# Attention, expert and MLP chain in one kernel: squares moved to ScalarE, waits moved, first routing batch spread over later units

## The chip, the cores and the metric

One core of a Trainium2 chip runs the whole program. The metric is the device time of one execution in microseconds (us); before, the median of three runs is 650.97 us (650.95 to 652.81). One further execution was recorded by the hardware profiler.

## The reference, cut to what matters

```python
# attention: B, H, S, D = 2, 8, 768, 64; 4 sink keys and a window of 128 keys
keep = is_sink | in_window                          # [S, S]
a = softmax(where(keep, q @ k.T / 8, -1e9))
x = (a @ v) laid out as [1536 tokens, 512]
# experts: E, F = 8, 1024; each token goes to one expert
xn = x / (norm(x) + 1e-6); en = emb / (norm(emb) + 1e-6)
logits = xn @ en.T / tau
idx = argmax(logits); gate = softmax(logits)[idx]
y[mask_e] = gate * (relu(x[mask_e] @ w1[e]) @ w2[e])    # for each expert e
# mlp: 512 -> 2048 -> 512
h = y @ w_in
out = maximum(0.01 * h, h) @ w_out                  # all float32
```

## The kernel before, in words

All float32 weights and activations of the experts and the MLP are split into a high and a low part (`hiA`, `loA` and so on), and each product is three matmuls (`three`: high by high, high by low, low by high). ScalarE makes the high part by a copy that rounds, VectorE the low part by a subtraction. Every engine has its own hand-written list of instructions; they meet only at semaphores.

**Attention.** The work is cut into 8 pairs of heads (`PAIRS`) of 6 tiles of 128 tokens, 48 units `u` (`UNITS`), and two units make one of 24 groups `g`. A unit goes through TensorE (`scores`), VectorE (`mask_unit`: mask and scale into `p_sb`), ScalarE (`exp_tile`), TensorE (`transposes`), ScalarE (`copy_pT`) and TensorE (`values`). TensorE's list for unit u is: scores of u+1, transposes of u, values of u-1. Once per pair TensorE makes the values' logits (L789, 14 matmuls), and waits for `mask_done` of the next unit before. Every second unit VectorE runs `group_out`: divides by the denominators into `xc`, stores the logits' share, and (`squares`, L1271 and L1273) squares and sums the group's tokens for their norms. In between ScalarE and VectorE split 16 chunks of the first expert's weights (`weight_high_0`, `weight_low_0`).

**Routing.** It has two batches, one per batch of 768 tokens. The first is interleaved with the units of pairs 4 to 6: the table `routing_at` in VectorE's `banded_path` says after which unit which step of `first_batch` runs, and `RANKS_AT` and `LIST_AT` say where TensorE counts ranks and makes the list. The second (`second_batch`) follows the last unit on all engines, TensorE filling its waits with `keep_busy` transposes whose result nobody reads. VectorE's part ends with the squares of the last two groups, `square_sums` and `slots_of_blocks`. GpSimd gathers the first block of 128 tokens as soon as the list `ids` stands, TensorE transposes it (L1015), ScalarE and VectorE split it (`xT_hi` L686, `xT_lo` L1649), and the first expert matmul (L1019) follows. After `xT_lo` VectorE runs the six steps of `last_block`, which work out the row numbers to which results are scattered.

**Experts.** Blocks of 128 tokens of one expert go one after another (16 here), each gathered and scattered by GpSimd with indirect DMAs. In the first block of an expert ScalarE and VectorE also split the next expert's 16 chunks of weights, in portions that `next_weights(range(...))` places between the block's own steps (`hT_hi` and `hT_lo` of the first half, `xT`, and the second half). TensorE's second product waits for `hT_lo` of its half.

**MLP.** SyncE loads the tokens (`y_in`) and the four 1 MB pieces of `w_out`, each as soon as its part of `raw` is free, and the last one only after the last scatter has landed (`y_stored`). TensorE transposes the tokens, adds the last block straight from `y_sb` (`last_added`, L1076), and then, for each of 3 token blocks and 16 steps f, runs `mlp_hidden` (f+1) and `mlp_out` (f). Between them lie ScalarE `g_sb` (L753), VectorE `g_sb` (L1699), ScalarE `gT_hi` (L756), VectorE `gT_lo` (L1701). In the first token block ScalarE and VectorE also split one chunk of `w_out` per step. Before the first step ScalarE waits for `y_stored`, as `g_sb` and its neighbours lie where `y_sb` lay; VectorE waits for the last gather (`gathered`) before `yT_lo` (L1682).

## Time and profile before

| | |
|---|---|
| runs, median of 3 | 650.97 us (650.95 to 652.81) |
| profiled execution, its own time | 650.19 us |
| its span, first to last instruction | 648.5 us |
| mean granted TensorE clock | 0.992 |
| busy: PE | 612.5 us (94%) |
| busy: PEld | 494.4 us (76%) |
| busy: DVE | 313.0 us (48%) |
| busy: ACT | 292.1 us (45%) |
| busy: POOL | 77.2 us (12%) |
| attention ends (last group's values) | about 147 us |
| experts' first and last matmul | 164 and 368 us |
| MLP's first matmul | 373 us |

PE is TensorE, PEld its weight loads, DVE VectorE, ACT ScalarE, POOL GpSimd, SP SyncE. A busy share is an average over stages with different limits; PE's matmuls are pipelined, so their records overlap, and what counts is where one starts late. "Idle before" and the name behind the arrow say what an instruction waited for last; "issue" is time for which the profile shows no release.

### The profile page before, as it was taken

The page shows a single profiled execution, that of the slowest core. Times are in us where ns is not written, and L with a number is a line of the kernel's source. Part 1 is how long each engine was busy: PE and PEld are TensorE (multiplying, and loading weights), DVE is VectorE, ACT ScalarE, POOL GpSimd, SP SyncE. Part 2 cuts the span into 40 slices and gives each one's busy share as a digit, 9 for nine tenths or more (in the row PEclk, how much of TensorE's full clock was granted, in tenths as well). Part 3 has the DMA queues.
Part 4 walks back from the last instruction along what each step waited for, and adds up shares of the span by engine and source line. Part 5 has one row for each costly group of instructions (what it writes and reads, how often), then busy time and mean ns, then how long its engine had stood idle before and what let it go on. Part 6 is the DMA issues. An engine that isn't in the chain of part 4 may idle for free.

```text
span 648.5 us, 10853 instructions
## 1 busy us (share of the span) xinstructions
PE 612.5 (94%) x3166; PEld 494.4 (76%) x3167; DVE 313.0 (48%) x865; ACT 292.1 (45%) x606; POOL 77.2 (12%) x185
## 2 busy tenths in 40 slices
PE   1999988997999999999999989999999999999997
PEld 0777666776778888887888768888878888788886
DVE  2567688787692253759144743333422222422222
ACT  1566665772593364768254824333432222422222
POOL 4000000000222222233232200000000000000000
PEclk9999999999799999999999989999999999999999
DMA  7256566433395146749526760000110000100001
GB/s 276 100 211 217 203 210 210 174 99 100 99 322 198 49 133 216 274 139 343 187 96 244 235 203 1 0 1 2 71 58 0 0 0 0 65 0 0 0 0 65
DMA packets 38690, 77.83 MB, mean 120 GB/s; under 512 B 3000, under 2 KB 15288, under 8 KB 38144
## 3 DMA queue, kind: packets, MB, share of 16 engines
q1 hardware_dynamic: 35568, 67.37, 29.8%
q0 software_dynamic: 2800, 9.18, 4.2%
q10 hardware_dynamic: 288, 0.88, 0.4%
q8 instruction: 15, 0.25, 0.2%
q14 instruction: 19, 0.16, 0.1%
HBM read 65.36 MB, written 12.06 MB: 119 GB/s over the span
## 4 chain that ended last, share of the span: by engine, by line
PE 52%; issue 24%; POOLq 9%; DVE 7%; DMA 3%; ACT 2%; DVEq 2%; POOL 1%; SPq 0%; ACTq 0%
PE bank L1019 13%; PE bank L1021 13%; PE bank L1020 13%; PE bank L808 3%; PE bank L821 2%; POOLq L536 2%; PE bank L789 2%; PE bank L848 2%; PE bank L849 2%; DVE p_sb L1232 1%; POOLq L521 1%; DMA v_flat<-in_v 1%; DMA tau_f<-in_tau 1%; POOLq L527 1%; PE bank L858 1%
## 5 line engine op out<-in xcount | busy, mean ns | idle before, releaser
L1699 DVE TENSOR_TENSOR g_sb<-g_sb,bank 128x512 f32<-128x512 f32 x48 | 33.0, 687 | 139.5 <-ACT g_sb L753 139.5
L753 ACT ACTIVATE g_sb<-bank 128x512 f32<-128x512 f32 x48 | 28.7, 597 | 144.2 <-PE bank L1021 144.2
L1019 PE MATMUL bank<-hiB,gT_hi 128*128 128x512 f32 x192 | 76.1, 397 | 3.2 <-DVE gT_lo L1701 3.0
L1019 PE MATMUL bank<-yT_hi,hiA 128*128 128x512 f32 x192 | 75.4, 393 | 0.1
L1020 PE MATMUL bank<-loB,gT_hi 128*128 128x512 f32 x192 | 75.4, 392 | 0.0
L1021 PE MATMUL bank<-hiB,gT_lo 128*128 128x512 f32 x192 | 75.2, 392 | 0.0
L1021 PE MATMUL bank<-yT_hi,loA 128*128 128x512 f32 x192 | 74.8, 389 | 0.0
L1020 PE MATMUL bank<-yT_lo,hiA 128*128 128x512 f32 x192 | 74.8, 389 | 0.0
L1635 DVE TENSOR_TENSOR loB<-raw,hiB 128x512 fp32r<-128x512 f32 x80 | 50.9, 685 | 26.9 <-ACT hiB L680 24.8
L591 ACT ACTIVATE p_sb<-p_sb,nmax 128x288 f32<-128x288 f32 (+1 forms) x96 | 43.9, 507 | 13.6 <-DVE nmax L1232 13.2
L680 ACT ACTIVATE hiB<-raw 128x512 fp32r<-128x512 f32 x80 | 45.2, 621 | 10.4 <-issue 6.1
L1701 DVE TENSOR_TENSOR gT_lo<-g_sb,gT_hi 128x512 fp32r<-128x512 f32 x48 | 33.2, 692 | 33.5 <-ACT gT_hi L756 33.5
L808 PE MATMUL bank<-k_sb,q_sb 64*128 64x288 f32 (+1 forms) x192 | 35.1, 442 | 14.3 <-issue 13.0
L1232 DVE CUSTOM_DVE_ANT_0 p_sb<-bank,mask 128x288 f32<-128x288 f32 (+1 forms) x96 | 37.5, 428 | 21.6 <-PE bank L808 17.5
L603 ACT ACTIVATE pT<-bank 128x256 f32<-128x256 f32 (+1 forms) x96 | 33.4, 387 | 32.1 <-PE bank L821 31.6
L1635 DVE TENSOR_TENSOR loA<-raw,hiA 128x512 fp32r<-128x512 f32 x64 | 39.7, 684 | 15.6 <-ACT hiA L680 13.3
L756 ACT ACTIVATE gT_hi<-g_sb 128x512 fp32r<-128x512 f32 x48 | 30.3, 632 | 36.5 <-DVE g_sb L1699 36.5
L1019 PEld LDWEIGHTS bank<-hiB,gT_hi 128*128 128x128 f32 x192 | 36.4, 190 | 12.3 <-DVE gT_lo L1701 4.9
L1644 DVE TENSOR_TENSOR hT_lo<-bank,hT_hi 128x512 fp32r<-128x512 f32 x32 | 22.0, 689 | 45.1 <-ACT hT_hi L714 39.6
L1019 PEld LDWEIGHTS bank<-yT_hi,hiA 128*128 128x128 f32 x192 | 36.1, 188 | 9.1 <-DVE yT_lo L1682 0.9
L1021 PEld LDWEIGHTS bank<-hiB,gT_lo 128*128 128x128 f32 x192 | 36.5, 190 | 7.7
L1020 PEld LDWEIGHTS bank<-loB,gT_hi 128*128 128x128 f32 x192 | 36.5, 190 | 7.4
(232 smaller groups left out, 1189.7 us busy)
## 6 DMA issues: line engine op xcount, KB each, us to landing
raw<-in_w SPq DMA_DIRECT2D x32, 1024.0 KB, 6.2
v_flat<-in_v SPq DMA_DIRECT2D x8, 584.0 KB, 8.3
raw<-in_w_in SPq DMA_DIRECT2D x4, 1024.0 KB, 4.9
raw<-in_w_out SPq DMA_DIRECT2D x4, 1024.0 KB, 8.8
vT_sb<-in_vT SPq DMA_DIRECT2D x8, 448.0 KB, 6.5
k_sb<-in_kT SPq DMA_DIRECT2D x7, 480.0 KB, 4.2
x_tokens<-xc SPq DMA_DIRECT2D x24, 128.0 KB, 1.9
y_in<-y_tokens SPq DMA_DIRECT2D x12, 256.0 KB, 4.2
```

What stands on the lines that cost most here:

```text
L591: act.activation(p, p, ACT.Exp, bias=nmax[:, 2 * (u % 2) + h:2 * (u % 2) + h + 1], scale=-1.0).then_inc(exp_done, 1)
L603: act.activation(pT[2 * (u % 2) + h][:, at], pT_ps[h][:, at], ACT.Copy).then_inc(pT_done, 1)
L680: act.activation(hi_w[:, j * WCH:(j + 1) * WCH], raw[:, j * WCH:(j + 1) * WCH], ACT.Copy).then_inc(whi_done, 1)
L756: act.activation(gT_hi[f % 2][:, :], g_sb[f % 2][:, :], ACT.Copy).then_inc(ghi_done, 1)
L808: pe.matmul(s_ps[2 * (u % 2) + h][:, 0:w], q_sb[n % 2][rows, i * P:(i + 1) * P], k_sb[n % 2][rows, c:c + w], start=True, stop=True).then_i ...
L1019: pe.matmul(ps, lhs_hi, rhs_hi, start=first_, stop=False)
L1020: pe.matmul(ps, lhs_hi, rhs_lo, start=False, stop=False)
L1021: return pe.matmul(ps, lhs_lo, rhs_hi, start=False, stop=last_)
L1232: dve.tensor_tensor_reduce(p_sb[:, g % 2, at, 0:w], s_ps[at][:, 0:w], m[:, 0:w], -SCALE, 3.0e38, ALU.add, ALU.min, nmax[:, at:at + 1]).the ...
L1635: dve.tensor_tensor(lo_w[:, at], raw[:, at], hi_w[:, at].bitcast(F32), ALU.subtract).then_inc(signal, 1)
L1699: dve.tensor_tensor(g_sb[f % 2][:, :], g_sb[f % 2][:, :], g_ps[f % 2][:, :], ALU.max).then_inc(leaky_done, 1)
L1701: dve.tensor_tensor(gT_lo[f % 2][:, :], g_sb[f % 2][:, :], gT_hi[f % 2][:, :].bitcast(F32), ALU.subtract).then_inc(glo_done, 1)
```

## The change

The squares of all groups are made by ScalarE, as activations with an accumulated sum, two units after the group; the sums have a place for each batch. The first routing batch starts one unit later and ends six later, on other units. The squares of the last two groups are out of VectorE's second batch, four of the six steps of `last_block` stand between the steps of `slots_of_blocks`, and the second `square_sums` comes after `xT_lo`. TensorE's last filler has 48 transposes in place of 36. In an expert's first block the portions of `next_weights` have other bounds. Around the start of the MLP three waits stand elsewhere, `last_at` and `y_sb` have other addresses, and it is now `w_out`'s second piece (and all behind it) that waits for the last scatter.

```diff
-RANKS_AT, LIST_AT = UNITS // 2 + 4, UNITS // 2 + 10
+RANKS_AT, LIST_AT = UNITS // 2 + 8, UNITS // 2 + 16
...
-        room_2 = s2("room_2", [P, TB // P * DM], F32)
+        room_2 = s2("room_2", [P, TB // P * DM + TB], F32)
+        last_at = s2("last_at", [P, TB], F32)
         y_sb = s2("y_sb", [P, DM], F32)
-        last_at = s2("last_at", [P, TB], F32)
+        room_3 = s2("room_3", [P, 96], F32)
...
             load_y(0)
-            for piece in range(3):
+            load_w_out(0)
+            sp.wait_ge(split_done[1], 4 * E + AHEAD)
+            sp.wait_ge(y_stored, total * 16 + DMA_AHEAD)
+            src = w_out[4 * P:8 * P, :].rearrange("(c p) f -> p c f", p=P)
+            sp.dma_start(raw[:, 2048:2 * 2048].rearrange("p (c f) -> p c f", c=4), src).then_inc(raw_in[1], 16)
+            for piece in range(2, 4):
                 load_w_out(piece)
-            sp.wait_ge(split_done[3], 4 * E + AHEAD)
-            sp.wait_ge(y_stored, total * 16 + DMA_AHEAD)
...
             norms(1)
-            pool.wait_ge(last_done, 1)
...
+            def squares(g):
+
+                gi, hp = g % 3, g // 3 % HP
+                act.wait_ge(x_done, g + 1)
+                if g > 1:
+                    act.wait_ge(squared, g - 1)
+                for t in range(2):
+                    mm = act.activation(gp[:, (2 * (g % 2) + t) * P:(2 * (g % 2) + t + 1) * P], xc[:, g % XR, t, :], ACT.Square,
+                                        accum_out=ss_all[:, g // (3 * HP), 2 * gi + t, hp:hp + 1])
+                mm.then_inc(squared, 1)
...
+                    if u % 2 == 0 and u > 3:
+                        squares(u // 2 - 2)
                     chunk_after(u)
-                    if u == UNITS // 2 + QT + 4:
+                    if u == UNITS // 2 + 2 * QT + 2:
                         gate_exp(0)
...
             early_places()
+            for g in (GROUPS - 2, GROUPS - 1):
+                squares(g)
             act.wait_ge(table_done, 1)
...
-            act.wait_ge(ss_done, 2)
...
-                        next_weights(range(1, 4))
+                        next_weights(range(1, 3))
...
-                        next_weights(range(4, 6))
+                        next_weights(range(3, 5))
...
-                        next_weights(range(6, 14))
+                        next_weights(range(5, 14))
...
             y_high(0, range(CD), yT0_ps)
-            act.wait_ge(y_stored, total * 16 + DMA_AHEAD)
...
+                    if f == 1:
+                        act.wait_ge(y_stored, total * 16 + DMA_AHEAD)
                     act.wait_ge(g_done, tb * CF2 + f + 1 + AHEAD)
...
-                keep_busy(36, pT_ps[0])
+                keep_busy(48, pT_ps[0])
...
-            def tokens(o, r, xs, stored_, before_):
+            def tokens(o, r, xs, stored_, before_, squared_=0):
 
                 dve.wait_ge(stored_, before_)
+                if squared_ > 0:
+                    dve.wait_ge(squared, squared_)
...
                 logits(o, r, gi, hp)
-                if g < GROUPS - 2:
-                    squares(xs, gi, hp)
...
-                if grouped:
-                    dve.wait_ge(x_done, GROUPS)
-                    for last in (GROUPS - 2, GROUPS - 1):
-                        squares(xc[:, last % XR, :, :], last % 3, HP - 1)
-                square_sums()
                 for step in range(5):
                     slots_of_blocks(step)
+                    if step < 4:
+                        last_block(step)
                     dve.drain()
...
-                routing_at = {25: (0, 2), 26: (1,), 30: (4,), 31: (5,), 32: (6,), 33: (7,), 34: (8,), 38: (10,)}
+                routing_at = {26: (0,), 28: (1,), 29: (2,), 34: (4,), 35: (7,), 36: (5,), 38: (6,), 39: (8,), 44: (10,)}
...
-            for step in range(6):
-                last_block(step)
-                dve.drain()
+            last_block(4)
+            dve.wait_ge(squared, GROUPS)
+            square_sums(1)
+            last_block(5)
             dve.drain().then_inc(last_done, 1)
...
-                        next_weights(range(0, 4))
+                        next_weights(range(0, 3))
                         h_low(k, 0)
-                        next_weights(range(4, 6))
+                        next_weights(range(3, 5))
                         x_low(k + 1)
                         h_low(k, 1)
-                        next_weights(range(6, 16))
+                        next_weights(range(5, 16))
...
             total = dve.value_load(itab[0:1, 2 * E:2 * E + 1], min_val=E, max_val=MAXB)
-            dve.wait_ge(gathered, total * 16 + 32)
...
+                    if f == 1:
+                        dve.wait_ge(gathered, total * 16 + 32)
                     dve.wait_ge(small_done, tb * CF2 + f + 1)
```

ScalarE's list around units 22 to 24, where L591 (L593 in the change) is the exponential, L603 (L605) the copy `copy_pT` and L578 (L580) a weight chunk; before:

```order
L591 ACTIVATE p_sb<-p_sb,nmax 128x288 x2
L578 ACTIVATE hiA<-raw 128x512
L603 ACTIVATE pT<-bank 128x256 x2
L591 ACTIVATE p_sb<-p_sb,nmax 128x288 x2
L603 ACTIVATE pT<-bank 128x256
L603 ACTIVATE pT<-bank 128x384
```

and with the change:

```order
L593 ACTIVATE p_sb<-p_sb,nmax 128x288 x2
L639 ACTIVATE gp,ss_all<-xc 128x128 x2
L580 ACTIVATE hiA<-raw 128x512
L605 ACTIVATE pT<-bank 128x256 x2
L593 ACTIVATE p_sb<-p_sb,nmax 128x288 x2
L605 ACTIVATE pT<-bank 128x256
L605 ACTIVATE pT<-bank 128x384
```

Two activations stand between the exponentials of an odd unit and the weight chunk, in every second unit from 4 on.

VectorE's list at the end of the second routing batch, from the last step of the table to the jump out of the attention's branch; before:

```order
L1326 TENSOR_TENSOR z<-lg,lmax 128x48
L1271 TENSOR_TENSOR x_sq<-xc 128x256
L1273 TENSOR_REDUCE ss_all<-x_sq 128x2
L1304 TENSOR_REDUCE ss<-ss_all 128x6
L1360 TENSOR_TENSOR later<-number,kbase 128x32x7
L1363 TENSOR_TENSOR later<-later,skipped 128x32x7
L1366 TENSOR_REDUCE slot_f<-later 128x32
L1368 TENSOR_TENSOR slot_f<-slot_f,number 128x32
L1370 TENSOR_SCALAR slot_of<-slot_f 128x32
L1606 UNCONDITIONAL_BRANCH
```

and with the change:

```order
L1382 TENSOR_TENSOR later<-later,skipped 128x32x7
L1398 TENSOR_SCALAR lg_all<-number,last_slot 128x104
L1399 TENSOR_SCALAR lg_all<-lg_all 128x104
L1385 TENSOR_REDUCE slot_f<-later 128x32
L1401 TENSOR_TENSOR lg_all<-lg_all 128x104
L1402 TENSOR_TENSOR lg_all<-lg_all 128x104
L1387 TENSOR_TENSOR slot_f<-slot_f,number 128x32
L1404 TENSOR_REDUCE last_id<-lg_all 128x1
L1405 TENSOR_TENSOR out_ids<-lg_all 128x104
L1389 TENSOR_SCALAR slot_of<-slot_f 128x32
L1645 UNCONDITIONAL_BRANCH
```

The four squares instructions and the sum are gone from here, and eight short ones of `last_block` have come in between the five of the slots.

## Rows read from the trace of the kernel before

**Rows 1.** Stretches; columns: us, each engine's busy us (count), PEclk, DMA, GB/s

```profile
84.00:119.00 35.00, 30.14 (x221) 22.68 (x220) 28.93 (x134) 21.92 (x63) 3.12 (x9) 1.00 0.52 180
125.00:140.00 15.00, 15.00 (x109) 11.06 (x108) 11.57 (x57) 9.91 (x27) 0.81 (x4) 1.00 0.43 136
```

**Rows 2.** Timeline of PE in the attention: start, us, line, work [idle before]

```profile
75.37 0.76 PE L808 MATMUL bank<-k_sb,q_sb 64*128 64x288 f32 x4 [0.87 <-DVE v_flat L1242]
88.35 1.38 PE L789 MATMUL bank<-enb,vT_sb 128*128 128x128 f32 x10 [1.70 <-DVE nmax L1232]
106.95 1.27 PE L789 MATMUL bank<-enb,vT_sb 128*128 128x128 f32 x9 [1.38 <-DVE nmax L1232]
```

**Rows 3.** Timeline of DVE at unit 25

```profile
85.24 0.42 DVE L1271 TENSOR_TENSOR x_sq<-xc 128x256 f32<-128x256 f32 x1
...
86.24 0.84 DVE L1299 TENSOR_REDUCE lg<-lg_all 128x48 f32<-128x384 f32 x1
```

**Rows 4.** Timeline of ACT, accumulating activations of the gates

```profile
115.24 0.29 ACT L634 ACTIVATE ez<-z,rn 128x8 f32<-128x8 f32 x1
...
115.53 0.29 ACT L634 ACTIVATE ez<-z,rn 128x8 f32<-128x8 f32 x1
```

**Rows 5.** Timeline of PE between attention and experts

```profile
161.74 0.63 PE L1015 MATMUL bank<-ident,x_blk 128*128 128x128 f32 x4 [2.29 <-issue]
...
164.33 0.80 PE L1019 MATMUL bank<-hiA,xT_hi 128*128 128x512 f32 x1 [1.52 <-DVE xT_lo L1649]
...
166.20 0.63 PE L1020 MATMUL bank<-loA,xT_hi 128*128 128x512 f32 x1
166.63 0.63 PE L1021 MATMUL bank<-hiA,xT_lo 128*128 128x512 f32 x1
```

**Rows 6.** Timeline of DVE in the same place

```profile
156.80 0.42 DVE L1271 TENSOR_TENSOR x_sq<-xc 128x256 f32<-128x256 f32 x1
...
160.75 0.18 DVE L1370 TENSOR_SCALAR slot_of<-slot_f 128x32 int32<-128x32 f32 x1
163.99 0.88 DVE L1649 TENSOR_TENSOR xT_lo<-bank,xT_hi 128x128 fp32r<-128x128 f32 x4 [3.06 <-issue]
```

**Rows 7.** Timeline of ACT in the same place, its first work in the expert loop

```profile
164.13 0.63 ACT L680 ACTIVATE hiB<-raw 128x512 fp32r<-128x512 f32 x1 [1.27 <-issue]
```

**Rows 8.** Stretches after the two seams, columns as in rows 1

```profile
164.00:170.00 6.00, 5.67 (x13) 4.46 (x14) 3.53 (x18) 0.78 (x2) 2.36 (x2) 0.50 0.18 48
382.00:385.00 3.00, 3.00 (x7) 2.44 (x8) 2.31 (x5) 1.31 (x3) 0.00 (x0) 0.50 1.06 319
```

**Rows 9.** Waits of PE, 170 to 372 us: total us, times, longest

```profile
PE bank L1019 <- DVE hT_lo L1644: 2.6, 7, 0.6
```

**Rows 10.** Timeline of DVE in the last expert's first block

```profile
359.42 1.89 DVE L1635 TENSOR_TENSOR loA<-raw,hiA 128x512 fp32r<-128x512 f32 x3 [0.52 <-ACT hiA L680]
361.23 0.68 DVE L1644 TENSOR_TENSOR hT_lo<-bank,hT_hi 128x512 fp32r<-128x512 f32 x1
```

**Rows 11.** Timeline of PE between experts and MLP

```profile
378.47 0.39 PE L1020 MATMUL bank<-yT_lo,hiA 128*128 128x512 f32 x1
378.70 0.39 PE L1021 MATMUL bank<-yT_hi,loA 128*128 128x512 f32 x1
381.94 0.80 PE L1019 MATMUL bank<-hiB,gT_hi 128*128 128x512 f32 x1 [2.85 <-DVE gT_lo L1701]
```

**Rows 12.** Timeline of ACT and DVE in the MLP's first steps

```profile
378.55 0.63 ACT L680 ACTIVATE hiB<-raw 128x512 fp32r<-128x512 f32 x1 [4.33 <-DMA y_tokens<-y_sb,dcopy]
...
389.26 0.60 ACT L753 ACTIVATE g_sb<-bank 128x512 f32<-128x512 f32 x1 [5.00 <-PE bank L1021]
...
391.28 0.69 DVE L1701 TENSOR_TENSOR gT_lo<-g_sb,gT_hi 128x512 fp32r<-128x512 f32 x1 [0.70 <-ACT gT_hi L756]
```

**Rows 13.** SP's issue of w_out's middle pieces; landing of x_blk, 350 to 385 us

```profile
366.01 2.77 SPq L380 DMA_DIRECT2D raw<-in_w_out  x2
...
DMA to landing us min/median/max: 3.3/6.0/8.6
```

More of the change, by code:

```diff
@@ L655, in general_path @@
                 experts_scaled()
+                for g in range(GROUPS - 2):
+                    act.drain().then_inc(squared, 1)
                 for b in range(B):
@@ L1264, in logits, with squares @@
                                   ALU.mult).then_inc(evicted, 1)
-            def squares(xs, gi, hp):
-                at = ss_all[:, 2 * gi:2 * gi + 2, hp:hp + 1] if isinstance(hp, int) else \
-                    ss_all[:, 2 * gi:2 * gi + 2, bass.ds(hp, 1)]
+            def squares(xs, b, gi, hp):
+                at = ss_all[:, b, 2 * gi:2 * gi + 2, hp:hp + 1] if isinstance(hp, int) else \
+                    ss_all[:, b, 2 * gi:2 * gi + 2, bass.ds(hp, 1)]
                 dve.drain()
@@ L1507, in first_batch @@
                 elif step == 2:
-                    square_sums()
+                    if grouped:
+                        dve.wait_ge(squared, 3 * HP)
+                    square_sums(0)
                 elif step == 3:
```

55 lines of the change are left out of this document (27 added, 28 removed).

## The prediction

> **What bounds the kernel now.** I read the busy shares first: TensorE has work for 94% of the span, so every stage is TensorE's unless a gap stands before one of its instructions, and the question is which of its gaps the change closes. The stretches, the waits and the timeline of TensorE show four kinds. First, the attention between 84 and 119 us: TensorE is busy 30.14 of 35.00 us and VectorE, drains not counted, 28.93, whereas from 125 to 140 us TensorE is busy all 15.00 [rows 1]. In the first of these stretches stand the gaps of 1.70 and 1.38 us behind VectorE's mask [rows 2]; four shorter ones make it about 4.9 us in all, which is the 4.86 that the stretch lacks. Second, the seam between attention and experts: TensorE stands for 2.29 us and then for 1.52 [rows 5]. Third, the experts: seven waits for `hT_lo`, 2.6 us together [rows 9]. Fourth, the seam between experts and MLP: one gap of 2.85 us [rows 11]. After each seam the granted clock is 0.50, the 1.2 GHz level, for some microseconds [rows 8], and back at 2.4 GHz afterwards. Everything else is matmuls back to back, which the change doesn't touch.
>
> **The sum, part by part**, against the profiled execution (650.19 us, span 648.5; it lies 0.8 below the median of the runs, 650.97).
>
> *Attention, VectorE's side.* Per group one multiplication and one reduction go, 0.42 us each, with their drains 1.0 us from 85.24 to 86.24 [rows 3]; 22 groups make 22 us of VectorE's time, of which only what lies under a gap counts. In the routing stretch VectorE is behind: the squares end at 86.24, then the logit sums of 0.84 us, and the mask for which TensorE waits 1.70 us comes after them [rows 2, 3]. Without the squares and with the first step one unit later, alone and without the square sums, most of it is covered. The three pairs of heads that carry routing hold 9 groups, 9 us of relief, against gaps of 4.9 us. The ranks and the list themselves (small matmuls) and the gates' burst on ScalarE stay in TensorE's or ScalarE's list, and unit 28 now has the longest step beside a weight chunk, so I leave 0.9 us of gaps: **-4.0 us**. Bounds: nothing (each gap replaced) and all 4.9. The gap of 0.87 us at 75.37 hangs on the load of `v` and stays [rows 2].
>
> *Attention, ScalarE's side.* It gains two accumulating activations of 128 columns per group. The nearest row is the gates' activation of 8 columns with its read of the accumulator: one every 0.29 us (115.24 to 115.53) [rows 4]. With 120 more columns I take 0.3 to 0.4, so 0.6 to 0.8 us a group. A group lasts about 5.1 us, in which ScalarE is busy 9.91/15.00, 3.4 us [rows 1]; 1.7 us are free. They stand between the exponentials and the weight chunk, so what is queued behind them is the chunk and the next `copy_pT`; since the mask of the next unit comes about 0.6 us earlier without VectorE's squares, the exponentials lose nothing. VectorE's new wait on `squared` asks for a group five groups back. Cost 0; bounds 0 and 0.2 us a group (4 us).
>
> Here a rule of the Trainium skill speaks against the change: "ScalarE: Activation LUTs", section "Rules for kernel authors", puts multiplications on VectorE, since it is the faster engine per element. No run here has made the move yet. By the rule it would cost time, as rival 4 below has it; the sum goes by rows 1, in which VectorE is the engine that is short.
>
> *First seam, the start.* Two pairs of squares, from 156.80 on, 1.0 us each, and the square sum of 0.3 go; eight short instructions of `last_block` come in, which I put at 0.18 us each, like the slots' last, 1.4 us with part of them inside drains that are there anyway. So the last of the slots (160.75) comes 0.9 us sooner [rows 6]. VectorE then jumps out of the branch, and its next instruction is 3.06 us away with "issue" as releaser [rows 6]. So the 0.9 us shorten this wait too, and `xT_lo` could start at 163.1. But TensorE has its own head of the loop over experts between L1015 at 161.74 and L1019 at 164.33; ScalarE's same head ends at 164.13 [rows 5, 7]. By that TensorE can ask for `xT_lo` little before 164.1. **-0.2 us**. "Advanced Engine Details and Errata", section "Control Flow Timing", of the Trainium skill gives 51 ns for a branch; by that the sooner end would bring nothing and the term would be 0, but the row shows 3.06 us of idle time at the jump. The fillers: 12 more transposes of 0.11 us each keep TensorE busy until 160.8 instead of 159.45. Whether its jump starts later by that is open. If the jump is worked off while the fillers drain, the start at 161.74 stays; if it waits for their end, all moves by up to 1.3 us. I take the first; bounds -0.3 and +1.1.
>
> *First seam, the clock.* At 1.2 GHz matmuls follow at 0.43 us (166.20 to 166.63), at 2.4 GHz at 0.23 (378.47 to 378.70) [rows 5, 11]. From 164.33 to 170.3 that is 14 matmuls by 0.20 us, 2.8 us. Before the fall TensorE had stood 2.29 and 1.52 us with eight short transposes between; before the other fall 2.85 us; the gap of 1.70 us in the attention was followed by none [rows 2, 5, 11]. With the longer filler the first gap is about 1.0 us and the second 1.3. That is nearer to the case without a fall, so I take **-2.8 us**; bounds 0 and -2.8.
>
> *Experts.* VectorE stands behind three more chunks, 359.42 to 361.2, before `hT_lo` at 361.23 [rows 10]. One chunk less (0.61 us) is as much as the longest of the seven waits (0.6), so nearly all of it goes [rows 9]: **-2.4 us**. ScalarE's portions shift likewise. What is late next: in the one portion before `y_sb` ScalarE has one chunk more, 0.5 us, which hides under the product except in the last block, below.
>
> *Second seam.* ScalarE's first weight chunk stands until 378.55, for the last scatter; then `g_sb` and three more steps lead to TensorE at 381.94 [rows 11, 12]. With the wait one step later `g_sb` follows its own matmuls. These end about 376.4; from `g_sb` (389.26) to the end of `gT_lo` (391.97) the steady chain takes 2.7 us [rows 12], so it would end at 379.1, while TensorE's own matmuls let it go on at 378.9. The gap shrinks to some 0.2 us. Against it, `y_sb` is copied about 0.3 us later because of the extra chunk. **-2.3 us**; bounds -1.5 and -2.7. The scatter itself must be early enough for the next step: its gather took 8.6 us to land, against 3.3 for one without company, with two pieces of `w_out` issued at 366.01 behind it [rows 13]. These now wait for the scatter, so gather and scatter land some 4 us sooner, and `w_out`'s later pieces are still 15 us ahead of their step.
>
> *Second seam, the clock.* Of 8 matmuls at the slow pitch after 381.94 each lost 0.20 us [rows 8, 11]; with no gap there is nothing to let the clock fall: **-1.6 us**.
>
> Sum: 4.0 + 0.2 + 2.8 + 2.4 + 2.3 + 1.6 = 13.3 us less, 636.9 by the profiled execution, 637.7 by the median; I say 638. What the measurement can tell from no change is about 0.3%, 2 us.
>
> **The rivals.**
> 1. *The clock falls at the first seam all the same*, perhaps with TensorE's jump moved by the longer filler. For it: both gaps remain, with little work between. Against: together they are 1.5 us shorter. Time: 638 + 2.8 = 640.8, with the jump up to 641.9. Chance 0.30.
> 2. *The attention's gaps are replaced.* The mask of unit 28 or 29, the gates' burst of 1.7 us or ScalarE's squares in units with chunk and routing keep TensorE waiting as long as now. For it: VectorE is full in this stretch, not by much. Time: 638 + 4.0 = 642. Chance 0.13.
> 3. *The second seam keeps its gap*, since something else than `y_stored` comes last there, such as the first piece of `w_out` or `y_sb`'s late copy. Against it: the profile names the scatter, and the piece is issued before 366. Time: 638 + 2.3 + 1.6 = 642. Chance 0.06.
> 4. *Slower: ScalarE becomes the attention's bound.* The place is the even units, where squares, chunk and copies follow each other. It decides once a group's squares cost more than the 1.7 us that are free. At 2.4 us a group, eight activations of rows 4's kind, 22 groups lose 0.7 each, 15.4 us, and the relief of 4.0 is void: 638 + 4.0 + 15.4 = 657. Against it: one activation every 0.29 us [rows 4]. It is also what the skill's rule on ScalarE would make of the move. Chance 0.02.
> 5. *The change doesn't do what it says:* the waits are behind others on the same engine, and all but VectorE's relief is void; 650.97 - 4.0 = 647. Chance 0.02.
>
> **How the numbers follow.** The forecast has 0.47. The predicted time is its 638. Its own bounds (jump, leftover gaps, ScalarE's share) reach from 635 to 640, and rivals 1 to 3 from 640.8 to 642, two of them together to 643.5. So the range is 635 to 643.5, which leaves out rivals 4 and 5 and pairs of misses. Faster by over 0.3% (below 649): 0.96; within 0.3%: 0.02; slower: 0.02.
>
> **What the changed profile would show.** Right: in the routing stretch, TensorE's gaps under 1.5 us in sum; a squares pair on ScalarE under 0.8 us; the first expert matmul 16.9 to 17.5 us after the attention's last values; 2.4 GHz behind it; waits for `hT_lo` under 0.5 us in sum; no gap over 0.5 us before the first L1019 of the MLP's second product, and no clock of 0.50 there. Wrong: a clock of 0.50 after the first seam (rival 1), gaps behind the mask or the exponentials as before (2), another releaser before the MLP's second product (3), ScalarE busy without a break in the attention (4).

## The result and the profile after

The change brings 2.75 us, not 13: the median of eight runs is 645.9 us (643.3 to 655.4), against 648.65 for the kernel before in the same series, a ratio of 0.9945 with a 95% interval of 0.992 to 0.997. 638.0 was forecast, 635 to 643.5 as the range, from a median of 650.97 of three runs. Ratios here and below leave out a kernel's slowest executions, those over 1.5% above its fastest. The profiled execution took 648.46 us (span 646.7), the sixth of the eight, and can be set against the 650.19 of before stretch by stretch. The borders are TensorE's: the last group's values, the first and last expert matmul, the first matmul of the MLP's second product, the last matmul.

| stretch of TensorE | forecast | before | after | difference |
|---|---|---|---|---|
| to the last values (attention) | -4.0 | 146.83 | 145.13 | -1.70 |
| to the first expert matmul (first seam, start) | -0.2 | 17.50 | 22.71 | +5.21 |
| to the last expert matmul (clock -2.8, experts -2.4) | -5.2 | 203.51 | 202.20 | -1.31 |
| to the MLP's second product (second seam) | -2.3 | 14.10 | 11.67 | -2.43 |
| to the last matmul (clock) | -1.6 | 262.72 | 261.22 | -1.50 |
| sum | -13.3 | | | -1.73 |

The second seam came as forecast in both of its terms; the first three rows miss 11.6 us. Timeline of TensorE of the kernel before, the borders that rows 5 and 11 don't have (start, us, engine, line, work, idle before):

```profile
15.11 0.59 PE L780 MATMUL bank<-ident,emb_sb 8*128 8x8 f32 x4 [1.36 <-ACT emb_sb L573]
146.83 0.66 PE L858 MATMUL bank<-v_flat,pT 128*128 128x292 f32 x2
367.84 0.39 PE L1021 MATMUL bank<-hiB,hT_lo 128*128 128x512 f32 x1
```

The same timeline of the change, from the start to the second seam:

```profile
14.36 0.59 PE L799 MATMUL bank<-ident,emb_sb 8*128 8x8 f32 x4 [1.71 <-ACT emb_sb L575]
145.13 0.66 PE L877 MATMUL bank<-v_flat,pT 128*128 128x292 f32 x2
153.79 6.92 PE L915 MATMUL bank<-ident 128*128 128x128 f32 x48
162.19 0.52 PE L1034 MATMUL bank<-ident,x_blk 128*128 128x128 f32 x3 [1.47 <-issue]
165.66 0.37 PE L1034 MATMUL bank<-ident,x_blk 128*128 128x128 f32 x1 [2.96 <-issue]
165.83 1.06 PE L915 MATMUL bank<-ident 128*128 128x128 f32 x4
167.84 0.79 PE L1038 MATMUL bank<-hiA,xT_hi 128*128 128x512 f32 x1 [0.95 <-issue]
370.04 0.39 PE L1040 MATMUL bank<-hiB,hT_lo 128*128 128x512 f32 x1
381.71 0.50 PE L1038 MATMUL bank<-hiB,gT_hi 128*128 128x512 f32 x1 [0.17 <-DVE gT_lo L1721]
```

At the second seam the gap of 2.85 [rows 11] is 0.17. At the first, between the third and the fourth of four transposes of one line, stands a gap of 2.96 us that the kernel before doesn't have: nothing that the profile shows is waited for. Of the attention's 1.70 us, 0.75 was there when it began (15.11 to 14.36), so that only 0.95 was won in it.

Waits of TensorE in the attention (14 to 147 us), then in the experts (170 to 372): total us, times, longest.

```profile
PE bank L827 <- DVE v_flat L1261: 6.6, 6, 2.7
PE bank L799 <- ACT emb_sb L575: 1.7, 1, 1.7
PE bank L840 <- ACT p_sb L593: 0.5, 1, 0.5
...
PE bank L1026 <- DMA x_blk<-x_tokens,gcopy: 1.4, 1, 1.4
PE bank L1038 <- DVE hT_lo L1662: 0.7, 2, 0.3
```

The gaps behind the mask [rows 2] are gone. In their place TensorE waits six times for `v_flat`, 6.6 us together. In the experts `hT_lo` costs 0.7 instead of 2.6 [rows 9], and a wait for a gathered block is new. The stretches (us, each engine's busy us, PEclk, DMA, GB/s), to set beside [rows 1, 8]:

```profile
84.00:119.00 35.00, 31.51 (x236) 24.16 (x234) 25.34 (x128) 25.54 (x81) 3.13 (x9) 1.00 0.60 203
125.00:140.00 15.00, 14.31 (x103) 10.73 (x102) 10.11 (x55) 11.92 (x40) 0.82 (x4) 1.00 0.31 98
164.00:170.00 6.00, 3.38 (x10) 2.60 (x10) 1.48 (x7) 0.91 (x2) 2.66 (x4) 0.50 0.10 18
382.00:385.00 3.00, 3.00 (x14) 2.42 (x14) 2.28 (x5) 1.33 (x3) 0.00 (x0) 1.00 0.97 365
```

VectorE has room (25.34 of 35 us), ScalarE is not full, and TensorE still lacks 3.5 us. After the first seam the clock is at 0.50, the 1.2 GHz level, as before; after the second it is at 1.00. ScalarE's squares cost what was taken for them, two of these pairs a group (timeline of ACT):

```profile
87.42 0.30 ACT L639 ACTIVATE gp<-xc 128x128 f32<-128x128 f32 x1
87.62 0.19 ACT L639 ACTIVATION_READ_ACCUMULATOR gp<-xc 128x1 f32 x1
87.71 0.30 ACT L639 ACTIVATE gp<-xc 128x128 f32<-128x128 f32 x1
```

One every 0.29 us, 0.58 us a group, under the 0.6 to 0.8 of the forecast.

### The profile page after: what moved, and what is told of

It is laid out like the page before. It is cut to its first block, busy times and chain, and to the rows that moved or that the text cites. A ratio compares the mean times of both kernels' runs of the same rounds, so it can differ in the third digit from the quotient of the medians.

```text
span 646.7 us, 10913 instructions
## 1 busy us (share of the span) xinstructions
PE 612.4 (95%) x3178; PEld 496.0 (77%) x3179; DVE 294.6 (46%) x817; ACT 304.5 (47%) x702; POOL 80.4 (12%) x185
## 4 chain that ended last, share of the span: by engine, by line
PE 74%; DMA 11%; issue 6%; DVE 4%; ACT 2%; POOLq 1%; SPq 1%; DVEq 1%; POOL 1%; ACTq 0%
PE bank L1038 20%; PE bank L1040 20%; PE bank L1039 20%; DMA v_flat<-in_v 7%; PE bank L827 3%; PE bank L840 2%; PE bank L1065 2%; PE bank L868 2%; PE bank L867 2%; DMA raw<-in_w 1%; DMA x_blk<-x_tokens,gcopy 1%; DMA tau_f<-in_tau 1%; PE bank L1026 1%; PE bank L877 1%; PE bank L808 1%
## 5 line engine op out<-in xcount | busy, mean ns | idle before, releaser
L827 PE MATMUL bank<-k_sb,q_sb 64*128 64x288 f32 (+1 forms) x192 | 35.4, 444 | 18.5 <-issue 11.9
L605 ACT ACTIVATE pT<-bank 128x256 f32<-128x256 f32 (+1 forms) x96 | 33.3, 387 | 31.4 <-PE bank L840 30.9
L593 ACT ACTIVATE p_sb<-p_sb,nmax 128x288 f32<-128x288 f32 (+1 forms) x96 | 43.6, 506 | 2.5 <-DVE nmax L1251 2.5
L1040 PEld LDWEIGHTS bank<-yT_hi,loA 128*128 128x128 f32 x192 | 36.1, 188 | 7.5
L1039 PEld LDWEIGHTS bank<-yT_lo,hiA 128*128 128x128 f32 x192 | 36.0, 188 | 7.4 <-issue 0.2
```

What stands on the lines that cost most here:

```text
L593: act.activation(p, p, ACT.Exp, bias=nmax[:, 2 * (u % 2) + h:2 * (u % 2) + h + 1], scale=-1.0).then_inc(exp_done, 1)
L605: act.activation(pT[2 * (u % 2) + h][:, at], pT_ps[h][:, at], ACT.Copy).then_inc(pT_done, 1)
L827: pe.matmul(s_ps[2 * (u % 2) + h][:, 0:w], q_sb[n % 2][rows, i * P:(i + 1) * P], k_sb[n % 2][rows, c:c + w], start=True, stop=True).then_i ...
L1039: pe.matmul(ps, lhs_hi, rhs_lo, start=False, stop=False)
L1040: return pe.matmul(ps, lhs_lo, rhs_hi, start=False, stop=last_)
```

## The experiments

Each stands beside the kernel before in its own series, whose median was 648.6 to 649.7 us. With the new portions the longest executions are part of what the change does, so lowest and highest stand beside the median. "Shifted" means 24 transposes more in the branch of TensorE that is not executed.

| run | kernel | median (lowest to highest) | ratio to before, interval |
|---|---|---|---|
| | the change | 645.9 (643.3 to 655.4) | 0.9945, 0.992 to 0.997 |
| e1 | 36 fillers | 646.3 (637.7 to 652.3) | 0.985, 0.980 to 0.990 |
| e2 | 36 fillers, 12 not executed | 647.6 (638.5 to 655.2) | 0.991, 0.987 to 0.995 |
| e3 | shifted | 647.5 (635.0 to 652.9) | none |
| e4 | v first | 647.1 (637.7 to 655.1) | 0.990, 0.986 to 0.995 |
| e5 | old portions | 649.0 (645.8 to 651.0) | 0.999, 0.997 to 1.001 |
| e6 | before + new portions + MLP start | 649.6 (642.6 to 654.7) | 0.996, 0.993 to 1.000 |
| e7 | before + v first | 649.0 (646.6 to 650.2) | 0.9995, 0.998 to 1.001 |
| e8 | v first, early jump | 638.5 (633.6 to 645.0) | 0.983, 0.978 to 0.988 |
| e9 | e8 with old portions | 636.5 (635.2 to 638.1) | 0.981, 0.978 to 0.983 |
| e10 | portions 2, 2, 12 | 648.7 (644.7 to 656.8) | 0.999, 0.996 to 1.002 |
| e11 | old portions, shifted | 644.1 (641.3 to 645.3) | 0.992, 0.989 to 0.994 |
| e12 | e8 with portions 3, 3, 10 | 635.8 (634.4 to 637.3) | 0.980, 0.977 to 0.983 |
| e13 | e11 with v first | 637.7 (636.6 to 639.5) | 0.983, 0.980 to 0.986 |
| e14 | e13, squares on VectorE | 644.6 (642.5 to 648.3) | 0.993, 0.991 to 0.995 |
| e15 | e11, squares on VectorE | 645.7 (643.2 to 648.8) | 0.994, 0.992 to 0.997 |
| e16 | before + MLP start | 644.9 (644.2 to 646.6) | 0.994, 0.992 to 0.996 |
| e17 | old portions, 36 fillers | 642.5 (641.4 to 644.9) | 0.990, 0.988 to 0.993 |
| e18 | e11 with portions 3, 3, 10 | 644.1 (639.8 to 646.8) | 0.992, 0.989 to 0.995 |

**The first seam: e1, e2, e3, then e5, e11, e17.**

```diff
-                keep_busy(48, pT_ps[0])
+                keep_busy(36, pT_ps[0])
...
             def general_path():
+                keep_busy(12, pT_ps[0])
                 experts_transposed()
```

The first hunk is in e1, e2 and e17; the second, in TensorE's branch that isn't executed, in e2, and with 24 in e3 and e11.

> The change with its last filler back at 36 transposes. Theory A (code position: the twelve more fillers are 24 more instructions of TensorE, which push the target of its jump to the end of a stretch of code that is at hand, and the next stretch comes late): the gap of 2.96 us between the third and the fourth L1034 transpose is gone (under 0.2), the first expert matmul comes 17 to 18 us after the attention's last values instead of 22.7, and the time is 3 to 6 us below the change's. Theory B (the gap is a wait for the gathered block or for VectorE or ScalarE, whatever the fillers): it stays at 2.5 to 3.5 us, and the time is within 1.5 us of the change's. Theory C (the fillers delay the jump by their own time, and nothing else): the first L1034 comes 1.3 us sooner and the 2.96 stay.

> As the one with 36 fillers, but 12 transposes stand in TensorE's branch that is not executed, so that everything behind it lies where it lies in the change. Theory A: the gap of about 2.9 us inside L1034 is there again although the executed instructions are those of the run before; the time is 2.5 to 5 us above that run's. Theory B or C: its profile equals that of the run with 36 fillers, and so does its time within 1 us.

> The change, all 48 fillers executed, with 24 transposes more in the branch of TensorE that is not executed. Theory A: the gap inside L1034 is gone (under 0.2), the first expert matmul comes 2.9 us sooner than in the change (19.8 us after the last values, 18.5 if the clock does not fall under the fillers), and the time is 3 to 5 us below the change's. Theory B: no difference. If theory C holds beside A, the first L1034 still comes 16.5 to 17 us after the last values, against 15 with 36 fillers.

The timeline of TensorE in e3, where the executed instructions are the change's, one for one:

```profile
147.39 0.66 PE L877 MATMUL bank<-v_flat,pT 128*128 128x292 f32 x2
156.85 6.08 PE L915 MATMUL bank<-ident 128*128 128x128 f32 x48
164.57 0.63 PE L1035 MATMUL bank<-ident,x_blk 128*128 128x128 f32 x4 [1.63 <-issue]
166.82 0.50 PE L1039 MATMUL bank<-hiA,xT_hi 128*128 128x512 f32 x1 [1.19 <-DVE xT_lo L1668]
```

The four transposes stand together, and the first expert matmul follows the last values by 19.4 us instead of 22.7. Instructions that are never executed take a gap of 2.96 us away: where TensorE's code lies decides it, and theory B is out. Of the profiles with 48 fillers all four without these instructions have the gap (the change, e4, e5, e10: 2.48 to 2.96 us), and none of the six with them (e3, e11, e13, e14, e15, e18). In e1 the gap is gone too (18.5 us). e2 is half a miss for A: the gap is not back inside the transposes, but one of "issue" stands a little behind, and costs 1 us against e1:

```profile
162.34 0.63 PE L1035 MATMUL bank<-ident,x_blk 128*128 128x128 f32 x4 [2.25 <-issue]
162.80 0.60 PE L915 MATMUL bank<-ident 128*128 128x128 f32 x4
165.35 0.58 PE L1039 MATMUL bank<-hiA,xT_hi 128*128 128x512 f32 x1 [1.94 <-issue]
```

So 12 transposes in the other branch don't make up for 12 in this one; how the positions count stays open. The profile's record of DMA queues holds one more sign. Its instruction queue moves code in pieces of 16 KB, and in each of these runs one piece starts within 1.1 us behind the first transpose:

| run | piece: start, us it took | what TensorE starts late | from the piece's end |
|---|---|---|---|
| the change | 163.25, 0.92 | fourth transpose, 165.66 | 1.49 us |
| e4 | 157.03, 1.25 | fourth transpose, 159.81 | 1.53 us |
| e5 | 162.62, 1.04 | fourth transpose, 165.15 | 1.49 us |
| e10 | 161.71, 1.46 | fourth transpose, 164.58 | 1.41 us |
| e2 | 162.82, 1.13 | first expert matmul, 165.35 | 1.40 us |
| e11 | 162.90, 1.05 | nothing | |

In e11 the first expert matmul starts 0.66 us behind the piece's end and waits for `xT_lo`. So the late instruction is, in all five, the one that follows a piece of code by 1.4 to 1.5 us. That it waits for this piece is read from these times; no run took the loading of code away.

The medians of e1 to e3 say little, since their executions spread over 15 to 18 us. That spread has another cause (next group); with it taken out by the old portions the same comparison is clear.

> The run with the old portions (649.0, narrow), with 24 transposes more in TensorE's branch that is not executed. Theory A: the gap inside L1034 (2.48 there) is gone and with the shorter stand the clock is low for a shorter time: 2.5 to 6 us below that run's median, 643 to 646.5. If the profile is right but the time does not follow (rival: the gap only takes the place of another wait, VectorE's jump or the gathered block): 647.5 or more.

> The change with the old portions and 36 fillers. Theory A with C: no gap inside L1034, first expert matmul 18 to 19 us after the last values (22.6 with 48 fillers in e5, 18.1 in e11), 3 to 5 us below e5's 649.0, so 644 to 646. If only the longer filler was at fault and not the position of the code: 36 fillers come out below e11's 644.06 by 1 us or more.

e5, which has the gap (2.48 us in its profile), takes 649.0; e11 644.1 and e17 642.5: e11 differs from e5 by code that isn't executed and gains 5 us, more than the gap. In the profile shown the clock stays up as well. e11's stretch behind the seam, beside the change's 0.50 above and that of before [rows 8]:

```profile
164.00:170.00 6.00, 5.39 (x26) 4.47 (x27) 3.00 (x9) 2.98 (x6) 2.36 (x2) 1.00 0.17 44
```

TensorE had stood there 1.87 and 1.19 us before its first expert matmul, not 2.29 and 1.52 as before [rows 5]. That is no rule: e18 has the same TensorE code at the seam, stood 1.96 and 1.19 us, and its stretch from 164 to 170 us is at 0.50, as is that of e17 (2.11 and 1.19). Whether 36 fillers are better than 48 where the code lies well is not decided: e17 lies 1.6 us below e11 by medians, but the intervals overlap.

**The experts: e5, e6, e9, e10, e12, e16, e18.**

```diff
-                        next_weights(range(0, 3))
+                        next_weights(range(0, 4))
                         h_low(k, 0)
-                        next_weights(range(3, 5))
+                        next_weights(range(4, 6))
...
-                        next_weights(range(5, 16))
+                        next_weights(range(6, 16))
```

These are VectorE's old portions, in e5, e9, e11, e13 to e15 and e17; e10 has 0 to 2, 2 to 4, 4 to 16, and e12 and e18 have 0 to 3, 3 to 6, 6 to 16. ScalarE's bounds go along. e6 and e16 take the kernel before and put in what the change has at the MLP's start, SyncE's order and the addresses with it:

```diff
-            act.wait_ge(y_stored, total * 16 + DMA_AHEAD)
...
+                    if f == 1:
+                        act.wait_ge(y_stored, total * 16 + DMA_AHEAD)
...
-            dve.wait_ge(gathered, total * 16 + 32)
...
+                    if f == 1:
+                        dve.wait_ge(gathered, total * 16 + 32)
```

> The change with the portions of next_weights of the kernel before. Theory F (with one chunk moved behind hT_hi and hT_lo, VectorE's last run of subtractions is eleven long instead of ten, GpSimd, which was seen waiting 4.5 to 5.7 us at its copy of the row numbers during that run against 4.35 at most before, issues the gather later, it meets the two 1 MB pieces, and TensorE waits 1.4 to 4.7 us for x_blk once in four of five profiles of the change and its kin): the wait of TensorE for x_blk is gone or under 1 us, the waits for hT_lo are back at 2 to 3 us, and no clock of 0.50 is seen between 190 and 300 us; the time is 0 to 3 us below the change's, its runs lie closer together. Rival (the wait for x_blk comes by chance, from where weights and gather happen to meet): it is there again at 1 to 5 us, and the time is 2 us above the change's, for the hT_lo waits.

> The kernel before with only the new portions and what the change does to the start of the MLP (waits, SyncE's order, addresses). By the prediction: hT_lo waits 2.6 to under 0.7, TensorE's gap before the MLP's second product 2.86 to about 0.2 and no clock of 0.50 behind it; 2.4 + 2.3 + 1.6 = 6.3 us less than before, if nothing replaces them. By theory F a wait for x_blk of 1 to 5 us stands somewhere between 190 and 280, in some executions with a fall of the clock behind it: 1 to 4 us less than before on the median. The attention and the first seam equal those of before (first expert matmul 17.5 us after the last values).

> The kernel before with only the change's waits, addresses and SyncE order around the start of the MLP. By the prediction 2.3 for the gap and 1.6 for the clock less than before: 3.9 us, 645.3 against 649.2, with a gap of 0.2 before the MLP's second product and no fall of the clock behind it, and a spread as narrow as that of the kernel before. If part of it depended on the new portions, under 2.5.

e16, the MLP's start alone, is 3.7 us faster by its ratio (interval 2.4 to 5.1) and 4.8 by medians; 3.9 was expected. e6 adds the new portions to it and loses all of it on the median: five executions lie at 642.6 to 645.7, seven at 649.5 to 654.7. Its profile is one of the upper group. Timeline of TensorE there, and GpSimd's of the same gather:

```profile
301.78 1.12 PE L1011 MATMUL bank<-ident,x_blk 128*128 128x128 f32 x4 [4.90 <-DMA x_blk<-x_tokens,gcopy]
303.12 0.63 PE L1024 MATMUL bank<-loB,hT_hi 128*128 128x512 f32 x1
303.55 0.63 PE L1025 MATMUL bank<-hiB,hT_lo 128*128 128x512 f32 x1
```

```profile
287.23 0.19 POOL L529 TENSOR_TENSOR carry<-zero_i 128x1 int32<-128x1 int32 x1 [1.10 <-issue]
291.83 2.36 POOL L531 COPY gcopy<-ids 128x1 int32 x1 [4.42 <-issue]
294.97 1.00 POOL L513 DMA_INDIRECT x_blk<-x_tokens,gcopy  x1 [0.78 <-issue]
```

and VectorE's and SyncE's in the same microseconds:

```profile
287.45 6.70 DVE L1639 TENSOR_TENSOR loB<-raw,hiB 128x512 fp32r<-128x512 f32 x11
...
291.77 2.78 SPq L326 DMA_DIRECT2D raw<-in_w  x2
```

GpSimd's copy of 128 row numbers, 0.19 us in the median, waits 4.42 and takes 2.36 us while VectorE runs through its eleven subtractions. The gather is issued at 294.97, behind two pieces of 1 MB, and lands 6.8 us later; TensorE has stood 4.90 us and goes on at the slow pitch (0.43 from 303.12). The 4.9 us and the slow stretch, some 9 matmuls by 0.2, are about what lies between the two groups. That VectorE holds GpSimd out is what "SBUF — State Buffer", section "SBUF: two separate sides", of the Trainium skill states: the two share a port pair with an exclusive lock, which a VectorE operation with two SBUF inputs takes against a GpSimd operation that reads SBUF. These subtractions have two such inputs, and the copy fits. No run here took the port apart from the rest, so the lock is argued. That the new portions bring the second group is shown, by e6 against e16, whose executions lie within 2.4 us.

e5 goes against this in its time. Its profile is as expected, with no wait for `x_blk` and 2.6 us for `hT_lo`, and its executions lie within 5.2 us, but its median is 3.1 us above the change's, where 0 to 3 below was expected: six of the change's eight executions (643.3 to 648.5) are faster than it. What the change's faster executions have and e5 lacks beyond the 1.9 us for `hT_lo` stays open.

> The run with v first and the early jump, with the portions of the kernel before. By theory F as it now stands (the new portions pay 2 us in hT_lo waits and cost 4 to 8 in those executions in which GpSimd's copy falls into VectorE's run of eleven, the gather then meets the second pair of 1 MB pieces, TensorE waits for x_blk and the clock falls): executions lie within 5 us of each other, none has a wait for x_blk above 0.5, and the median is 636 to 640, near the middle of the two groups in which the run with new portions fell (633.6 to 636.1 and 641.0 to 645.0). Rival (the spread comes from the seam's clock): the spread stays at 10 us.

> The change with one more chunk moved behind: VectorE's portions 2, 2 and 12 instead of 3, 2 and 11. Theory F, dose: GpSimd's copy falls into the long run more often, waits for x_blk in at least one place (2 to 6 us, perhaps in two), more than half of the executions at 649 us or above, median 1 to 4 us above the change's 645.9. Rival (x_blk's wait has another cause): same median within 1 us, or lower, since hT_lo is still better covered.

> v first, early jump, and portions of 3, 3 and 10 on VectorE (1 to 3, 3 and 8 on ScalarE): the portion ahead of the first half's hT_lo is short as in the change, the long run as in the kernel before. Theory F: no wait for x_blk above 0.5, narrow spread; hT_lo's waits 0.6 to 1.5 us instead of 2.6, as only the second half's can grow; median 1 to 2 us below the run with the old portions, 634 to 638. Rival (what matters is the number of chunks ahead of the transposes of x, not the length of the run): as in the change, two groups of executions 6 us apart.

> The change with portions 3, 3 and 10 and 24 transposes in the branch that is not executed. Against e11, which has the old portions (644.06): 0.5 to 2 us less, narrow spread, no wait for x_blk above 0.5. If the chunks ahead of the transposes of x decide: two groups of executions some 6 us apart.

e9 has no wait for `x_blk`, and its executions lie within 3 us, those of e8, which differs by the portions alone, within 11. GpSimd's wait ahead of `gcopy` over the experts is 24.9 us with 4.3 the longest in the kernel before, 28.5 and 4.9 in the change, 35.6 and 5.7 in e10:

```profile
POOL dcopy L540 <- issue: 44.8, 15, 5.8
POOL gcopy L531 <- issue: 35.6, 16, 5.7
```

e10 is 2.8 us above the change by medians, six of its twelve executions at 649.9 or more, but in its profile it has one wait for `x_blk` (2.4 us), not more or longer ones. With 3, 3 and 10 (e12) no wait for `x_blk` is left and GpSimd's longest ahead of `gcopy` is 3.8, as in e9, though the sum is 29.0; `hT_lo` no longer holds TensorE, `h_sb` does instead, 1.4 us. It is 0.6 us below e9, and e18 equals e11 by medians. This form brings 0 to 1 us, not the 1 to 2 expected (0.5 to 2 for e18), and e18's executions spread over 7 us, where a narrow spread was expected, with no wait for `x_blk` in its profile.

**The attention: e4, e7, e13 to e15.**

```diff
             for n in range(PAIRS):
                 if 0 < n < PAIRS - 1:
                     sp.wait_ge(pvs_done, 2 * n)
                     load_v(n + 1)
+                if n > 1:
+                    weights_after(n - 1)
...
-                if n in raw0_after:
-                    load_piece(0, raw0_after[n], raw0_in[raw0_after[n]])
-                if n in raw1_after:
-                    load_piece_1(raw1_after[n])
```

`weights_after` issues the 1 MB piece that stood at the end of that turn.

> The change, with each 1 MB piece of the first experts' weights issued behind the next load of v instead of just ahead of it. Theory D (the attention, freed of VectorE's gaps, is held by the loads of v, which share the engines of the DMA with the piece issued 1.3 us ahead): the loads of v land after 5.5 to 7 us instead of a median of 8.0, TensorE's waits for v_flat (6.6 us in six places) fall below 3, and the attention ends 3 to 4 us sooner; time 3 to 4 us below the change's. Theory E (the load's own length and its issue behind the freed buffer bind, whatever runs beside it): landings stay at 7.5 to 8.5 and the waits at 5.5 to 7 us; time within 1 us. Against D: a chunk of weights that now comes late can hold ScalarE up to 1.5 us at a time.

> The kernel before with the order of v and the weight pieces of the first experts changed as in the run of the change that had v first, nothing else. If VectorE alone bound the attention before (theory G: relief of VectorE and of the loads only pay together): only the gap of 0.87 behind v_flat goes, 0 to 1 us less than before, and the gaps of 1.70 and 1.38 behind the mask stay. If the loads of v held it already (rival): the attention ends 3 us or more sooner, 3 us or more less in all.

In the change the loads of `v` take 8.0 us in the median to land, most of them issued 0.4 to 1.7 us behind a piece of 1 MB; in e4 5.7, and the waits for `v_flat` fall from 6.6 to 0.9 us. The attention ends some 6 us sooner, more than the 3 to 4 expected. The time doesn't follow: e4's median is 1.2 us above the change's, where 3 to 4 below was expected, with executions over 17 us. With the old portions and the shifted code, where the spread is 3 to 4 us, the same order brings 6.3 us (e13 against e11). In the kernel before the loads took 8.3 us, no less than in the change, and the same order brings nothing though they then take 6.0 (e7, 0.9995): the gaps of 1.70 and 1.38 stay, VectorE held it there.

e14 and e15 give the squares back to VectorE:

```diff
                 logits(o, r, gi, hp)
+                if g < GROUPS - 2:
+                    squares(xs, g // (3 * HP), gi, hp)
```

> The change with v first, the old portions, all 48 fillers, and 24 transposes in TensorE's branch that is not executed. Against the same without v first (644.06): by theory D 4 to 6.5 us less, 637.5 to 640. Against the run with v first, old portions and the early jump (636.45): theory C gives the early jump 1.5 to 3.5 us, first L1035 at 16.5 to 17 us after the last values here against 13 to 14 there. If the jump's start is worth nothing, the two medians are within 1 us.

> As the run before, with the squares of all groups back on VectorE (two units later than ScalarE made them they stand in group_out, the last two groups' in the second batch), and the routing spread as in the change. If VectorE's relief is what lets the attention use the earlier v (theory G): gaps behind nmax or v_flat return, 2 to 5 us more than with ScalarE's squares. If the spread alone gives it (rival H): under 1 us more in the attention, and 0 to 1 us at the seam for the last two groups' squares.

> The same without v first: squares on VectorE, routing spread, old portions, shifted code. The neighbour with ScalarE's squares has 644.06. If v's loads hold the attention in both, the squares' place matters little: 0 to 2 us more. If squares and loads add up: 3 to 5 us more.

From the first of the experts' small transposes (14 to 15.5 us) to the last values, in these profiles, and the medians:

| squares on | v as in the change | v first |
|---|---|---|
| VectorE | 133.75 us, 645.7 (e15) | 131.40 us, 644.6 (e14) |
| ScalarE | 131.08 us, 644.1 (e11) | 125.37 us, 637.7 (e13) |

Each mend alone is worth 1 to 3 us, both together 8. The kernel before, with squares on VectorE and the old `routing_at`, has 131.72, less than e15: in these two profiles the new spread of the routing by itself brings nothing. Waits of TensorE in e13, then in e14:

```profile
PE bank L834 <- DVE v_flat L1269: 1.4, 2, 0.7
```

```profile
PE bank L843 <- ACT p_sb L600: 2.7, 4, 1.2
PE bank L811 <- DVE nmax L1255: 1.8, 6, 0.6
```

With VectorE's squares waits behind the mask and for the exponentials are back, whatever the loads do (e15 has 1.6 and 2.7 us of them).

**The jump: e8, e9 against e13.**

```diff
-                keep_busy(48, pT_ps[0])
+                keep_busy(12, pT_ps[0])
...
             def first_x_transposed():
+                keep_busy(8, pT_ps[0])
                 pe.wait_ge(x_done, GROUPS)
                 pe.wait_ge(gathered, 16)
```

> The change with v first, 12 transposes instead of 48 before TensorE's jump and 8 behind it, ahead of its wait for the gathered block. If the fillers in front hold the jump back (theory C): the first L1034 comes 14 to 15 us after the last values (17.1 in the change, 16.2 with 36 fillers), the first expert matmul 16 to 17.5, since VectorE has its own jump until about 16 us; with the attention 6 us sooner 635 to 639 in executions without falls of the clock beyond those of the kernel before. If the jump starts with the last value of the tables and not behind the fillers: L1034 at 16.2 as with 36. Against it: with more idle time the clock may fall at the seam for longer, 3 to 5 us more.

The timeline of TensorE in e9:

```profile
139.52 0.66 PE L884 MATMUL bank<-v_flat,pT 128*128 128x292 f32 x2
150.90 1.07 PE L922 MATMUL bank<-ident 128*128 128x128 f32 x8 [1.39 <-issue]
152.37 0.63 PE L1042 MATMUL bank<-ident,x_blk 128*128 128x128 f32 x4 [0.40 <-DMA x_blk<-x_tokens,ids]
155.74 0.50 PE L1046 MATMUL bank<-hiA,xT_hi 128*128 128x512 f32 x1 [2.30 <-DVE xT_lo L1675]
```

and in e13:

```profile
139.91 0.66 PE L884 MATMUL bank<-v_flat,pT 128*128 128x292 f32 x2
156.87 0.63 PE L1042 MATMUL bank<-ident,x_blk 128*128 128x128 f32 x4 [1.45 <-issue]
159.13 0.50 PE L1046 MATMUL bank<-hiA,xT_hi 128*128 128x512 f32 x1 [1.19 <-DVE xT_lo L1675]
```

The fillers in front do hold the jump: without them the transposes come 12.9 us after the last values instead of 17.0, and now truly wait for the gather. The first expert matmul follows at 16.2 instead of 19.2, held by `xT_lo`: VectorE's own jump is next (3.04 us idle with no releaser ahead of it). Of these 3 us only 1.3 show between the medians (637.7 and 636.5), under the 1.5 to 3.5 expected: in e9 the matmuls behind the seam run at the slow pitch for a while (granted clock 0.57 from 156 to 160 us), in e13 they don't.

## Why the prediction was wrong

1. **Attention, -4.0: off by 2.3 to 3.** Its own steps held: VectorE's gaps went, and ScalarE's squares cost 0.58 us a group. The step that failed is "The gap of 0.87 us at 75.37 hangs on the load of `v` and stays". It was read as one gap of fixed size; it was the edge of a second bound. With VectorE faster, TensorE waited for all six loads issued in the attention, 7.7 to 9.9 us after each was issued. e13 against e11 gives 6.3 us for the loads, e7 none while VectorE is slow. Rival 2 named other culprits (mask, exponentials, the gates) and came near in size.
2. **First seam, start, -0.2: +5.2.** The bound of +1.1 did not hold. The sum counted the time of the fillers, not the place that they push the code behind them to; that was 2.96 us (e3, e11). And "If the jump is worked off while the fillers drain, the start at 161.74 stays" was the wrong one of the two: the first transpose comes 17.1 us after the last values instead of 14.9, and with fewer fillers it comes sooner (e9), as rival 1 had it. Of these 2.15 us, 1.3 are the twelve fillers and 1.5 a fall of the clock that no bound counted, already under the fillers: the 48 took 6.92 us, against 5.44 in e11, where the first transpose comes at 15.8. The idle time behind them was 0.8 shorter. Why the clock fell there in some profiles (e7 too) and not in others stays open.
3. **First seam, clock, -2.8: nothing.** Rival 1 holds: the clock fell, and 14 matmuls from 167.84 on went at the slow pitch, as many as before. The failed step is "With the longer filler the first gap is about 1.0 us and the second 1.3": they were 1.47, 2.96 and 0.95. In five profiles without the 2.96 us, with gaps of 1.45 to 1.87 and 1.19 to 1.28, the clock behind them is 1.00 (e3, e11, e13, e14, e15), but in e18, e1 and e17 (1.96 to 2.11 and 1.18 to 1.19) it fell. So the miss follows in part from the step before; the size put for the first gap was too small even where the code lies well.
4. **Experts, -2.4.** TensorE's waits for `hT_lo` fell by 1.9, as forecast. What was left out is the third engine: the moved chunk lengthens VectorE's last run, and GpSimd, which prepares the gather in just that run, was not looked at. It costs 1.4 us in the change's profile and some 6 in the upper group of e6. That the run of subtractions is what holds GpSimd is argued, and e5's time doesn't bear the account out.
5. **Second seam, -2.3 and -1.6: right,** with 2.43 and 1.50, and 3.7 (2.4 to 5.1) by e16 alone.
6. **Rival 4** did not come: ScalarE was busy 25.54 of 35 us. The rule of the Trainium skill in "ScalarE: Activation LUTs", section "Rules for kernel authors" (multiplications on VectorE), would have kept the squares where they were; with v first that is 6.8 us slower here (e14 against e13), with the loads as in the change 1.6 (e15 against e11). The 51 ns for a branch in the Trainium skill, "Advanced Engine Details and Errata", section "Control Flow Timing", are far from what the traces show at this jump: TensorE stands 1.39 us with nothing waited for even in e9.

The misses 1 and 4 have one root: a relief was booked against the gaps that it closes, without asking what is late next on the queues that the rows don't name, SyncE's in the one and GpSimd's in the other.

## What to carry to other kernels

A short gap with an unusual releaser can be a second bound showing through: before booking a relief, ask how far each load lands ahead of its user, and mend both together. After any change in the number of instructions ahead of a jump, look behind the jump for an idle time with no releaser and for a piece of code on the instruction queue inside it, and move the code by some instructions that are not executed to see whether it is the position. When a run of work on VectorE becomes longer, follow GpSimd too, and look at the spread of executions, not only at the median: here two groups came from whether a gather was late. The portions 3, 3 and 10 with v first and the early jump (e12, 635.8 us, 2.0% below the kernel before) beat both kernels.

## What the runs showed of the hardware

- Code that is never executed changed the time by 5 us (e5 to e11), with a gap of 2.48 us a few instructions behind a jump gone (2.96 in the change). In five profiles the late instruction follows a 16 KB piece of the instruction queue by 1.4 to 1.5 us. "Advanced Engine Details and Errata", section "Sequencer Memory", of the Trainium skill gives the sequencer an instruction cache of 16 KB; whether it is this one that the pieces fill is not shown by any run here.
- A copy of 128 numbers on GpSimd took 2.36 us after a wait of 4.42 beside a run of eleven subtractions on VectorE (e6), against 0.19 in the median.
- A load of 584 KB landed after 8.0 us in the median with a 1 MB piece issued 0.4 to 1.7 us ahead of most of them, and after 5.7 with the two in the other order (e4; 8.1 and 6.4 in e11 and e13).
